# A mixture-of-experts kernel: weight pieces on GpSimd, tile lists by SyncE, and the hidden tile turned half on VectorE

## The diff under test

ScalarE carries two feature quarters of each hidden tile instead of three, and VectorE turns the other two straight from their bank, eight 32x256 operations instead of four. Piece 0 of w1 and of w2 gets its low part from GpSimd, which takes it between old_rows and send_rows of its step; piece 1 stays with VectorE. Each piece has a semaphore of its own. In the steps of ScalarE and VectorE split_turned moves from the start of a step to the end of the one before, and split_weights(after, 0) moves from behind turn_direct (on ScalarE from before split_tile) to the place behind it. The lists of tokens (meta_x, meta_y), loaded by GpSimd's queue before, are loaded by SyncE, between its weight loads, and by ScalarE for the first tiles.

```diff
@@ -60,7 +60,7 @@
 QUADS = P // BLOCK
-CARRIED = 3
+CARRIED = 2
...
@@ -323,18 +323,15 @@
-        w_hi_done = [sem(f"w{p + 1}_hi_done") for p in range(2)]
-        w_lo_done = [sem(f"w{p + 1}_lo_done") for p in range(2)]
+        w_hi_done = [[sem(f"w{p + 1}_hi_done{q}") for q in range(2)] for p in range(2)]
+        w_lo_done = [[sem(f"w{p + 1}_lo_done{q}") for q in range(2)] for p in range(2)]
         ld_mx = [sem(f"ld_mx{i}") for i in range(2)]
         ld_my = [sem(f"ld_my{i}") for i in range(2)]
-        list_x = [sem(f"list_x{i}") for i in range(2)]
-        list_y = [sem(f"list_y{i}") for i in range(2)]
         got_x = [sem(f"got_x{i}") for i in range(2)]
         got_prev = [sem(f"got_prev{i}") for i in range(2)]
         sent_y = [sem(f"sent_y{i}") for i in range(2)]
         xgT_made, xgT_hi_done, xgT_lo_done = sem("xgT_made"), sem("xgT_hi_done"), sem("xgT_lo_done")
...
@@ -386,6 +383,15 @@
 
             row = entry(eng, T_ROW, g, 0, LIST - P)
             eng.dma_start(dst[:, s, :], lists[bass.ds(row, P), :]).then_inc(done, 16)
+
+        def weight_rest(eng, word, p, q):
+
+            e = word & (W_TURN - 1)
+            par = word & 1
+            alone(eng, w_hi_done[p][q], e + (1 if p or q else 0))
+            w = slice((2 * p + q) * QUARTER, (2 * p + q + 1) * QUARTER)
+            part = lambda k: ew[:, bass.ds(1 - par, 1), k, w].rearrange("p o n -> p (o n)")
+            eng.tensor_tensor(part(1), raw[:, w], as32(part(0)), ALU.subtract).then_inc(w_lo_done[p][q], 1)
 
         def load_k(eng, b, t):
@@ -539,19 +545,30 @@
                         expert = entry2(sp, T_NEXT, g, 0, E - 1)
-                        sp.wait_ge(w_lo_done[p], e * 2 + q + 3)
+                        sp.wait_ge(w_lo_done[p][q], e + 2)
                         load_raw(expert, p, q)
 
             sp.wait_ge(tab2_done, 1)
             alone(sp, got_x[1], 32)
             load_weights(0, 0)
+            load_weights(1, 0)
+            load_weights(0, 1)
             pair = entry(sp, T_PAIR, 0, PAIR_LOW, PAIR_HIGH)
 
-            with sp.Fori(0, pair) as i:
+            with sp.Fori(1, pair) as i:
                 for s in range(2):
-                    load_weights(2 * i + s + 1, 0)
-                    load_weights(2 * i + s, 1)
-
+                    g = 2 * i + s
+                    alone(sp, got_x[s], i * 16 + 32)
+                    load_meta(sp, meta_x, s, g + 4, ld_mx[s])
+                    alone(sp, sent_y[1 - s], (i + s) * 16)
+                    load_meta(sp, meta_y, 1 - s, g + 1, ld_my[1 - s])
+                    load_weights(g, 0)
+                    load_weights(g - 1, 1)
+
+            with sp.If(entry(sp, T_TWO, 0, 0, 1)):
+                alone(sp, sent_y[1], pair * 16)
+                load_meta(sp, meta_y, 1, 2 * pair + 1, ld_my[1])
+            alone(sp, ld_mx[1], pair * 16 + 32)
             alone(sp, sent_y[0], pair * 16 + 16)
             alone(sp, sent_y[1], pair * 16)
...
@@ -618,10 +635,10 @@
             def gather_x(s, count, free, known=N):
                 alone(pool, xgT_made, free)
-                if isinstance(count, int) and count <= 2:
+                if isinstance(count, int):
                     pool.wait_ge(ld_mx[s], count * 16)
                 else:
-                    alone(pool, list_x[s], (count - 2) * 16)
+                    alone(pool, ld_mx[s], count * 16)
...
@@ -629,7 +646,7 @@
             def old_rows(s, count, free):
 
-                alone(pool, list_y[s], (count - 1) * 16)
+                alone(pool, ld_my[s], count * 16)
...
@@ -641,12 +658,16 @@
 
-            def step(i, s):
+            def split_weights(before, this):
+                with pool.If((before >> 3) & 1):
+                    weight_rest(pool, before, 1, 0)
+                with pool.If((this >> 3) & 1):
+                    weight_rest(pool, this, 0, 0)
+
+            def step(i, s, before, this):
                 gather_x(1 - s, i + s + 2, 2 * i + s + 2)
                 old_rows(s, i + 1, (i + s) * 16)
-                load_meta(pool, meta_y, 1 - s, 2 * i + s + 1, list_y[1 - s])
-                alone(pool, got_x[1 - s], (i + s + 2) * 16)
-                load_meta(pool, meta_x, 1 - s, 2 * i + s + 5, list_x[1 - s])
+                split_weights(before, this)
                 send_rows(s, 2 * i + s + 1)
 
             def old_rows_again(count, free):
@@ -674,40 +695,33 @@
             pool.wait_ge(tab_done, 1)
-            pool.wait_ge(rec_sent, 16 * 2 * TJ * NCH)
-            pool.wait_ge(got_x[0], 32)
-            load_meta(pool, meta_x, 0, 4, list_x[0])
             pair = entry(pool, T_PAIR, 0, PAIR_LOW, PAIR_HIGH)
             gather_x(1, 2, 2)
             alone(pool, ld_my[1], 16)
-            alone(pool, sent_y[0], 16)
-            load_meta(pool, meta_y, 0, 2, list_y[0])
             gather_x(0, 3, 3)
-            alone(pool, got_x[1], 32)
-            load_meta(pool, meta_x, 1, 5, list_x[1])
             send_rows(1, 2)
-            alone(pool, got_x[0], 48)
-            load_meta(pool, meta_x, 0, 6, list_x[0])
             prior = entry(pool, T_PRIOR, 0, PAIR_LOW - 1, PAIR_HIGH - 1)
+            pool.wait_ge(tab2_done, 1)
             with pool.Fori(1, prior) as i:
-                for s in range(2):
-                    step(i, s)
-            step(prior, 0)
+                first, second, third = (word_of(pool, 2 * i + k - 1) for k in range(3))
+                step(i, 0, first, second)
+                step(i, 1, second, third)
+            first, second = (word_of(pool, 2 * prior + k - 1) for k in range(2))
+            step(prior, 0, first, second)
             gather_x(0, prior + 3, 2 * prior + 3)
             old_rows(1, prior + 1, (prior + 1) * 16)
-            load_meta(pool, meta_y, 0, 2 * prior + 2, list_y[0])
+            with pool.If((second >> 3) & 1):
+                weight_rest(pool, second, 1, 0)
             alone(pool, sent_y[0], prior * 16 + 16)
             old_rows(0, prior + 2, prior * 16)
             send_rows(1, 2 * prior + 2)
             with pool.If(entry(pool, T_TWO, 0, 0, 1)):
                 old_rows_again(pair, pair * 16)
-                load_meta(pool, meta_y, 1, 2 * pair + 1, list_y[1])
             send_rows(0, 2 * pair + 1)
             with pool.If(entry(pool, T_TWO, 0, 0, 1)):
                 old_rows(1, pair + 1, pair * 16)
                 send_rows(1, 2 * pair + 2)
 
-            alone(pool, list_x[1], pair * 16)
             alone(pool, got_x[0], pair * 16 + 32)
             alone(pool, got_x[1], pair * 16 + 16)
@@ -991,7 +1005,8 @@
 
             def expert_in(g, s, e, par, last=False):
 
-                pe.wait_ge(w_lo_done[0], e * 2 + 2)
+                for q in range(2):
+                    pe.wait_ge(w_lo_done[0][q], e + 1)
                 pe.wait_ge(xgT_lo_done, g + 1)
                 if last:
...
@@ -1282,8 +1301,6 @@
                 for b in range(CARRIED):
-                    if b == 2:
-                        act.wait_ge(direct_done, g - 1)
...
@@ -1317,30 +1334,26 @@
                         nc.scalar.activation(ew[:, bass.ds(1 - par, 1), 0, w].rearrange("p o n -> p (o n)"),
-                                             raw[:, w], ACT.Copy).then_inc(w_hi_done[p], 1)
-
-            def next_tile(i, s, word, end=False):
+                                             raw[:, w], ACT.Copy).then_inc(w_hi_done[p][q], 1)
+
+            def step(i, s, this, after, end=False):
+
                 g = 2 * i + s
+                split_tile(g + 2, s)
                 if end:
                     relu(g + 1)
                 else:
                     relu_crossed(g + 1, 1 - s)
-                split_weights(word, 1)
-
-            def step(i, s, this, after, end=False):
-
-                g = 2 * i + s
-                split_turned(g)
-                split_weights(after, 0)
-                split_tile(g + 2, s)
-                next_tile(i, s, this, end)
+                    split_weights(this, 1)
+                    split_turned(g + 1)
+                    split_weights(after, 0)
 
             def split_second(p, q):
 
                 act.wait_ge(ld_raw[p][q], 32)
...
@@ -1379,24 +1392,29 @@
 
+            act.wait_ge(rec_sent, 16 * 2 * TJ * NCH)
             act.wait_ge(tab_done, 1)
             pair = entry(act, T_PAIR, 0, PAIR_LOW, PAIR_HIGH)
+            alone(act, got_x[0], 32)
+            load_meta(act, meta_x, 0, 4, ld_mx[0])
             split_tile(3, 1)
+            load_meta(act, meta_x, 1, 5, ld_mx[1])
+            alone(act, sent_y[0], 16)
+            load_meta(act, meta_y, 0, 2, ld_my[0])
             act.wait_ge(tab2_done, 1)
             prior = entry(act, T_PRIOR, 0, PAIR_LOW - 1, PAIR_HIGH - 1)
+            split_turned(2)
             with act.Fori(1, prior) as i:
                 first, second = word_of(act, 2 * i), word_of(act, 2 * i + 1)
                 step(i, 0, first, second)
                 third = word_of(act, 2 * i + 2)
                 step(i, 1, second, third)
```

(65 more changed lines are left out.)

## What the kernel has to compute

```python
def reference(**kwargs):
    attn_out = _attn_ref(**attn_kwargs)                  # 4 x 8 heads x 576 x 64
    x = np.ascontiguousarray(attn_out.transpose(0, 2, 1, 3)).reshape(B * S, H * D)
    x = _moe_ref(x=x, **moe_kwargs)                      # softplus(x @ w_in) @ w_out, 2304 x 512, 2048 features
    return _moe2_ref(x=x, **moe2_kwargs)

# _moe2_ref: N, D, E, F = 2304, 512, 8, 1024
    noisy_logits = x @ w_gate + np.log1p(np.exp(x @ w_noise)) * noise
    top2 = np.argpartition(-noisy_logits, 2, axis=1)[:, :2]     # top2_w: softmax over the two
    for e in range(E):
        for k in range(2):
            mask = top2[:, k] == e
            h = np.maximum(x[mask] @ w1[e], 0.0)
            out[mask] += top2_w[mask, k, None] * (h @ w2[e])
```

## Baseline

| | |
|---|---|
| time, median of 3 (lowest, highest) | 985.99 us (984.86, 986.24) |
| profiled execution, its time and its span | 983.57 us, 981.8 us |
| busy: TensorE, VectorE, ScalarE, GpSimd | 98%, 53%, 57%, 26% of the span |
| granted TensorE clock | 0.996 |
| TensorE, VectorE, ScalarE, GpSimd busy from 720 to 820 us | 93.5, 82.0, 77.4, 39.4 us of 100 |
| VectorE's w1 pieces begin from 690 us on (timeline) | 700.80, 712.16, 724.37 (two), 739.19, 751.79, 775.80, 789.57, 800.42, 812.65 us |

### Profiler output for the unedited kernel

How to read it: one execution, slowest core, us unless ns; L and a number is a source line. 1 busy time by engine, 2 the same in 40 slices (tenths; PEclk the granted TensorE clock), 3 DMA queues, 4 the chain that set the end, 5 groups by cost and what they waited for, 6 DMA issues and landing times.

```text
span 981.8 us, 20988 instructions
## 1 busy us (share of the span) xinstructions
PE 959.2 (98%) x5550; PEld 820.9 (84%) x5551; DVE 519.1 (53%) x1031; ACT 555.7 (57%) x1107; POOL 260.2 (26%) x278
## 2 busy tenths in 40 slices
PE   9999999999999999999999999999989999999995
PEld 8889998998998998998887888887877777888884
DVE  3666632432433433445576445575689687544541
ACT  3247755555555555567545555565687776555551
POOL 4640000020020110210334433333434334433342
PEclk9999999999999999999999999999999999999998
DMA  9873450000000000052306221244366442222211
GB/s 310 295 232 129 140 193 1 1 33 1 1 32 0 0 32 0 0 208 104 122 19 237 83 68 60 64 141 144 104 236 237 161 135 96 84 64 64 64 45 35
DMA packets 39531, 97.66 MB, mean 99 GB/s; under 512 B 10541, under 2 KB 16045, under 8 KB 35376
## 3 DMA queue, kind: packets, MB, share of 16 engines
q1 hardware_dynamic: 25536, 68.59, 20.0%
q0 software_dynamic: 13520, 27.93, 9.3%
q10 hardware_dynamic: 432, 0.59, 0.2%
HBM read 81.31 MB, written 20.37 MB: 104 GB/s over the span
## 4 chain that ended last, share of the span: by engine, by line
PE 93%; issue 2%; DVE 1%; DMA 1%; ACT 1%; DVEq 0%; POOL 0%; POOLq 0%; ACTq 0%
PE bank L858 28%; PE bank L860 28%; PE bank L859 27%; PE bank L755 2%; PE bank L766 2%; PE bank L950 2%; PE bank L781 1%; PE bank L908 1%; PE bank L818 1%; PE bank L721 1%; PE bank L736 0%; DMA prev<-out,meta_y 0%; DMA out<-ysb,meta_y 0%; PE bank L915 0%; ACT ew L1319 0%
## 5 line engine op out<-in xcount | busy, mean ns | idle before, releaser
L1288 ACT ACTIVATE hid<-bank 32x256 f32<-32x256 f32 x456 | 171.0, 375 | 9.5 <-PE bank L860 4.4
L606 POOL DMA_INDIRECT lists<-rec,slot x36 | 35.7, 991 | 376.6 <-DVE slot L1573 367.5
L858 PE MATMUL bank<-ew,xgT_hi 128*128 (+1 forms) x328 | 129.4, 395 | 4.6 <-issue 2.5
L858 PE MATMUL bank<-ew,hT_hi 128*128 (+1 forms) x320 | 128.7, 402 | 4.1 <-DVE hT_lo L1720 4.1
L1474 DVE SCALAR_TENSOR_TENSOR act_t<-bank,act_t 128x384 f32<-128x384 f32 x90 | 50.2, 557 | 151.2 <-ACT act_t L1203 150.3
L858 PE MATMUL bank<-xs_hi,mw 128*128 128x384 f32 x384 | 129.9, 338 | 0.0
L860 PE MATMUL bank<-xs_hi,mw 128*128 128x384 f32 x384 | 129.5, 337 | 0.0
L859 PE MATMUL bank<-xs_lo,mw 128*128 128x384 f32 x384 | 128.9, 336 | 0.0
L860 PE MATMUL bank<-ew,xgT_lo 128*128 (+1 forms) x328 | 128.0, 390 | 0.0
L859 PE MATMUL bank<-ew,xgT_hi 128*128 (+1 forms) x328 | 127.8, 390 | 0.0
L860 PE MATMUL bank<-ew,hT_lo 128*128 (+1 forms) x320 | 125.1, 391 | 0.0
(11 more groups left out here) (237 smaller groups left out, 1741.9 us busy)
## 6 DMA issues: line engine op xcount, KB each, us to landing
raw<-w_ex SPq DMA_DIRECT2D x32, 1024.0 KB, 4.9
stage<-w_ff SPq DMA_DIRECT2D x16, 512.0 KB, 3.3
out<-blank SPq DMA_DIRECT2D x3, 1536.0 KB, 11.0
x_rows<-x2sb SPq DMA_DIRECT2D x6, 768.0 KB, 3.8
kbuf<-kN SPq DMA_DIRECT2D x16, 256.0 KB, 4.5
vbuf<-vN SPq DMA_DIRECT2D x16, 256.0 KB, 5.2
qbuf<-qT SPq DMA_DIRECT2D x15, 256.0 KB, 5.0
kTd<-kT SPq DMA_DIRECT2D x9, 256.0 KB, 5.9
```

The costliest lines, as they stand in the source:

```text
L606: pool.indirect_dma_start(out=lists[:, :], out_offset=bass.IndirectOffsetOnAxis(ap=slot[:, j, k:k + 1], axis=0), in_=rec[:, j, k, :], in_o ...
L858: pe.matmul(o, a_hi, b_hi, start=first, stop=False)
L1288: last = nc.scalar.activation(crossed[b * BLOCK:(b + 1) * BLOCK, a, :, :], m1_feat[s][b // 2][a * BLOCK:(a + 1) * BLOCK, b % 2, :, :], ACT ...
```

## Forecast, written ahead of the run

TensorE was taken to set the end, almost without gaps in the expert part. 986 + 10.8 + 10 + 6 - 3 = 1009.8 us, lowered to 1006 because waits partly take each other's place; range 994 to 1017.

## On the chip

The kernel now needs 4.1% more time.

| | before | changed |
|---|---|---|
| time, median | 985.42 us (984.57 to 986.24, 4 runs) | 1026.25 us (1023.65 to 1026.39, 4 runs) |
| ratio, 95% interval | | 1.0408 (1.0388 to 1.0428) |
| span of the profiled execution | 981.8 us | 1021.6 us |
| idle time of TensorE in the span | 981.8 - 959.2 = 22.6 us | 1021.6 - 966.2 = 55.4 us |
| busy time of TensorE | 959.2 us | 966.2 us, with as many matmuls |

The account below looks back on a forecast made before the run.

Parts of the forecast that it names:

- VectorE is late only where pieces crowd it; at most 4 us come back: VectorE's queue: moving piece work to GpSimd gives back at most about 4 us; the sum takes 3.
- The pieces of w1 now come after expert_out and the next expert_in needs them, 5.4 us at each expert of two tiles: split_weights(after, 0) behind split_turned: TensorE waits 5.4 us for copies and pieces at each of two experts, +10.8.
- 12 us for the single tile's w1 piece on GpSimd: Piece 0 behind send_rows and old_rows: ready about 12 us after m2_done instead of 2.0, so +10.
- 6 us for its w2 piece: Single tile's w2 piece 0: 12 us after the next m2_done, where expert_out starts after 6, so +6.
- These waits partly take each other's place, so 1006 instead of 1009.8: TensorE's added waits: they partly replace one another, so the summed 1009.8 us was lowered to 1006.
- On the other side, 980 us: Pieces' operands ready early, none delays TensorE; only hT_lo and single-tile waits vanish, 986 - 6 = 980 us; faster 0.08.

## Afterwards

### Why the prediction was right in direction and too small

The main cause of the measured outcome is that the weight pieces are made too late: in the changed kernel TensorE waits 37.1 of its 46.4 us directly for them, 12.7 us for VectorE's pieces at their new place and 24.4 us for GpSimd's. This is the mechanism that was forecast. Four things made the loss larger than forecast (1026.25 us against 1006, between 994 and 1017). The sum had nothing for TensorE's clock behind a long wait (7.0 us of busy time) and nothing for what comes behind a late piece (one more wait, of 7.7 us); its two waits for GpSimd's pieces were 6.4 us too small together (12 and 6 us, measured 14.8 and 9.6); and it took off 3.8 us for an overlap of the waits that did not occur.

There is also a second cause, which the first one hides: the order of SyncE's waits, which the forecast did not price. SyncE waits for a send of output rows before it loads a list, and only then issues weight loads whose part of raw may long be free; with the lists alone moved, one such load was issued 15.0 us late and TensorE waited 12.4 us behind it. All times are medians of the change with parts undone; before is 985 us:

| | pieces at the old place, all on VectorE | at the new place, all on VectorE | at the new place, piece 0 on GpSimd |
|---|---|---|---|
| SyncE: lists and their waits ahead of the weight loads | 1017.99 | 1016.14 | 1026.25 (the change) |
| SyncE: weight loads ahead of the lists | 988.3 | 1010.61 | 1023.39 |

Along the lower row the new place costs 22.3 us and GpSimd's pieces 12.8, 35.1 together. In the first column the order of SyncE's waits costs 29.7 us, and moving the lists alone in the kernel before made it 1016.87 us. Each of the two causes is enough for a loss of 3%, and they cover each other. On top of SyncE's order the place and GpSimd's pieces add only 8.3 us (1026.25 - 1017.99). With both of them as changed, undoing SyncE's order gave only 2.9 us, and the intervals of the two ratios overlap; taking the lists off SyncE altogether, back to GpSimd's queue, gave nothing (1035.57 us).

- **"VectorE is late only where pieces crowd it; at most 4 us come back": held.** The 4.1 us for hT_lo and the 2.0 us for xgT_lo of before are gone in the changed kernel. With loads in time and all pieces on VectorE at the old place, though, there were 13.8 us of waits for xgT_lo; the trace has VectorE turning two quarters ahead of it.
- **"The pieces of w1 now come after expert_out and the next expert_in needs them, 5.4 us at each expert of two tiles": the mechanism held, the size was a little low.** TensorE waited 6.34 and 6.35 us, because the hand-overs between the engines were not in the sum (0.5 us from ScalarE's piece, ended at 718.1, to VectorE's at 718.6, and 0.4 us from that one's end at 720.9 to the matmul at 721.3): +12.7 instead of +10.8. At the new place with all pieces on VectorE it waited 24.6 us in three places.
- **"12 us for the single tile's w1 piece on GpSimd": 14.8 measured.** The sum y started 2.8 us after expert_out, behind a weight piece of 2.29 us that VectorE had before it, not at once; from its start to the send's were 1.7 us, where 0.7 were summed. From the send's start to the piece's were 5.4 us, less than the 6.2 to 7.5 us summed (5.2, and 1 to 2.3), and the subtraction took 4.5: 2.8 + 1.7 + 5.4 + 4.5, and 0.4 us to the matmul. Four times the 1.11 us of a 128x512 operation, 4.5, met the mean of 4.59.
- **"6 us for its w2 piece": 9.6 measured.** TensorE's six microseconds of other work stood, but the sum y started only at 768.41 us, 4.8 us after the expert_out before it (769.61 - 6.0 = 763.6), since VectorE had waited 2.77 us for a late high part and split a piece for 2.29 us ahead of it. GpSimd's piece began at 774.46.
- **Left out: what comes behind a late piece.** A load may reuse raw only when the low part is made, and SyncE issues in order. It issued three loads only when GpSimd's two pieces had ended, ScalarE stood 19.25 us and TensorE 7.7 us, 4.3 of them because a piece of GpSimd held up VectorE's operation (told in the last section). SyncE's list loads do not explain this one: with the weight loads ahead of them ScalarE still waited 18.9 us, and with the lists off SyncE 19.1 us.
- **Left out: the lists on SyncE.** The prediction had given them no row and no term; the list move by itself was the largest loss of any single part (1016.87 us alone), though on top of the others it is small.
- **Left out: the clock.** Each wait of 6 to 15 us left TensorE at 1.2 GHz, and the next 24 matmuls took 6.9 to 8.4 us instead of 5.6; its busy time grew by 7.0 us with as many matmuls. The Trainium skill, "TensorE: Matmul & The Clock Gate", Part 1, names two levels of the granted clock, 2.4 GHz when busy and 1.2 GHz after idling; the trace agrees, with a first matmul of 0.79 us behind a long wait and 0.49 us behind a short one.
- **"These waits partly take each other's place, so 1006 instead of 1009.8": wrong.** They stand at different tiles and added up: 12.7 + 14.8 + 9.6 + 7.7 = 44.8 us, and 7.0 by the clock, less the 8.6 us of before, of which 1.6 remained as issue, and 5.4 us at the end, come to 39.4 of the 39.8 us by which the span grew.
- **"On the other side, 980 us": did not occur.** The nearest was the kernel with the pieces back and the weight loads ahead of the lists, 988.3 us, ratio 1.0034 (1.0018 to 1.0049), slower still than before.

ScalarE's wait for one load spread to hT_hi, split_tile and the relu, which stand behind it in ScalarE's order. The Trainium skill, "PSUM — Partial Sum Buffer", section "Engine vs sequencer instructions", states that the queues of ScalarE, VectorE and GpSimd are strict FIFO. The traces agree: with the lists alone moved, split_tile began at 736.57 us, at once after the late piece, which took 1.91 us from 734.64.

Not settled: why the changed kernel with only the pieces' old place restored (1027.16 us) had a wait of 24.2 us for GpSimd; no run took it apart. No run exchanged the two carried quarters or the move of split_turned by itself. Together with the lists on SyncE behind the weight loads they are what is left in the kernel of 988.3 us, 3.7 us above its kernel before (984.64), although its end is 5.2 us shorter; that the quarters lengthen its short waits for xgT_lo is read from its trace. The kernel with GpSimd's pieces at the old place and the weight loads ahead was not run.

### What to carry to other kernels

Work off the critical path, moved to another place, has a deadline: count the tiles between where it is made and where it is used, for the smallest group in the data (here an expert of one or two tiles), not the average one. An in-order queue that loads data must not wait for a late event ahead of a load whose buffer is long free; moving two lines ahead of four in SyncE's loop was worth 29.7 us, with the pieces at their old place on VectorE. If one part is undone and nothing comes back, a second cause may cover the first: undo them together, and then one at a time from the good side.

### What the runs showed that was not expected

**VectorE held up by GpSimd.** The operation for hT_lo reads two tensors in SBUF. Of its 76 executions the longest took 694 ns before and 5010 ns in the changed kernel, the median 684 ns in both:

```profile
L1737 DVE SCALAR_TENSOR_TENSOR hT_lo<-turned_h,hT_hi x76: 672/684/5010, 525.0 to 1000.4; 128x512 fp32r<-128x512 f32 x76
```

The long one began at 794.92 us, 0.05 us after a piece of GpSimd (794.87 to 799.38), and ended at 799.93, 0.55 us after it. Two more began beside a piece of GpSimd and show the same: the one of 831.39 us took 2.07 us and ended 0.55 us after its piece (828.32 to 832.91), the one of 863.16 took 2.12 us and ended 0.57 us after its own (860.06 to 864.71).

```profile
860.06 4.65 POOL L394 TENSOR_TENSOR ew<-raw,ew 128x2048 f32 x1
...
863.16 2.12 DVE L1737 SCALAR_TENSOR_TENSOR hT_lo<-turned_h,hT_hi 128x512 fp32r<-128x512 f32 x1
```

Operations that began beside GpSimd's pieces but read one input, or one of two from a bank, kept their time: xgT_lo 0.69 us at 774.08 and the turning 1.29 us at 774.69, beside the pieces of 774.46 to 783.47. The Trainium skill, "SBUF — State Buffer", section "SBUF: two separate sides", states that a VectorE operation with two SBUF inputs and a GpSimd operation that reads SBUF lock each other out for a whole instruction. The trace agrees, with 4.3, 1.4 and 1.4 us added to these three operations; the 4.3 us were part of the 7.7 us wait. No run took GpSimd's piece away from beside that operation and kept all else.

**A shorter end.** From the end of the last send's issue to the end of the span the kernel before took 981.8 - 973.8 = 8.0 us (issue 972.77 to 973.78), the changed one 1021.6 - 1019.0 = 2.6 us. The changed kernel with its lists back on GpSimd took 1034.1 - 1026.0 = 8.1 us, the kernel before with nothing but the lists moved 1013.5 - 1010.9 = 2.6. All nine kernels with the lists on SyncE and ScalarE took 2.6 to 3.2 us. So the lists there instead of on GpSimd's queue gave back 5.4 us at the end in the changed kernel, and 4.8 us or more in the others; by what mechanism no run shows.
